# Moving a small copy from VectorE to ScalarE, and the hash and the turn ahead of the transposes on TensorE

### What does this kernel compute?

```python
q_bits = (np.einsum('bhsd,dk->bhsk', q, proj) > 0)      # 6 bits: the hash
k_bits = (np.einsum('bhsd,dk->bhsk', k, proj) > 0)
q_bucket = np.sum(q_bits * powers, axis=-1)
k_bucket = np.sum(k_bits * powers, axis=-1)
mask = q_bucket[:, :, :, None] == k_bucket[:, :, None, :]
scores = scale * np.matmul(q, k.transpose(0, 1, 3, 2))
scores = np.where(mask, scores, -1000000000.0)
scores = scores - np.max(scores, axis=-1, keepdims=True)
attn = np.exp(scores)
attn = attn / (np.sum(attn, axis=-1, keepdims=True) + 1e-09)
out = np.matmul(attn, v)
x = _moe_ref(out, ...)     # gated MLP with spatial mixing
x = _moe2_ref(x, ...)      # layer norm, MLP, residual
```

### What was edited?

On TensorE the transposes of a step move behind the turn and the hash, where a step has one. The copy of a head's sums moves from VectorE to ScalarE, which writes the same tile behind the rounded copies of the first tile of the next head; the last head's copy stands behind ScalarE's last step.

```diff
--- before.py
+++ after.py
@@ -787,7 +787,6 @@
                     if n + 2 < TILES or not last:
                         pe.wait_ge(exp_done, g0 + n + 1)
                         scores((n + 2) % TILES, pair + (n + 2) // TILES)
-                    transposes(g0 + n, n)
                     if n % T == T - 1 and n > T:
                         pe.wait_ge(bits_made, hh0 + n // T + 3 if hashed else HEADS)
                         turn(hh0 + n // T - 1)
@@ -797,6 +796,7 @@
                             pe.wait_ge(rden_copied, hh0 + n // T)
                         pe.wait_ge(qk_in, 32 * (hh0 + n // T + 2))
                         hash_planes(qk_raw)
+                    transposes(g0 + n, n)
                     if last and n >= 3 * HC:
                         if n < TILES - 1:
                             times_v(pair, 2, range(HC * (n % HC), HC * (n % HC) + HC))
@@ -1081,8 +1081,15 @@
                         act.wait_ge(pt_ready, 2 * (g0 + n) + j + 1)
                         rounded(PTh[m][:, HC * j:HC * (j + 1), r * P:(r + 1) * P],
                                 pt(n, j).rearrange("p (k q) -> p k q", k=HC), pt_hi)
+                    if n % T == 0 and n >= T:
+                        copy_sums(hh0 + n // T - 1, (n // T - 1) % 2)
                     if n % T == T - 1 and n > T:
                         copy_turned(hh0 + n // T - 1)
+
+            def copy_sums(hh, s):
+
+                act.wait_ge(exp_done, T * (hh + 1))
+                nc.scalar.activation(sum_copy[s][:, :], sums[:, T * s:T * (s + 1)], ACT.Copy).then_inc(sums_copied, 1)
 
             def copy_turned(hh):
 
@@ -1221,6 +1228,7 @@
             steps(NP - 2, range(T, TILES), True)
             steps(NP - 2, range(TILES, TILES + T), False)
             steps(NP - 1, range(T, TILES), False, last=True)
+            copy_sums(HEADS - 1, 1)
             copy_o(HEADS - 1, 1, LAST_O_BANK)
             act.wait_ge(g_in, 16)
             for b in range(B):
@@ -1307,11 +1315,6 @@
                 nc.vector.tensor_scalar(halves(dst[at, :]), bank[at, to:to + 2, 0:C], lowest[at, :], height[at, :],
                                         ALU.is_ge, ALU.mult).then_inc(first_rows, 1)
 
-            def copy_sums(hh, s):
-
-                nc.vector.tensor_scalar(sum_copy[s][:, :], sums[:, T * s:T * (s + 1)], 1.0, 1.0, ALU.mult,
-                                        ALU.mult).then_inc(sums_copied, 1)
-
             def inverse(hh):
                 dve.wait_ge(den_done, hh + 1)
                 passed(dve)
@@ -1325,8 +1328,6 @@
                     if n + 2 < TILES or not last:
                         maximum(g0 + n + 2, (n + 2) % TILES)
                     pt_lo(g0 + n, n)
-                    if n % T == 0 and n >= T:
-                        copy_sums(hh0 + n // T - 1, (n // T - 1) % 2)
                     if n % T == HC and n > T:
                         inverse(hh0 + n // T - 1)
                     if hashed and n % T == 1:
@@ -1337,7 +1338,6 @@
 
             def finish():
 
-                copy_sums(HEADS - 1, 1)
                 inverse(HEADS - 1)
 
             def statistics(src, t, n, bn_done, mv_done):
```

### What does the profiler show before the change?

The page is one execution under the profiler, slowest core; times in us unless marked ns, Lnnn a source line. Parts: engine busy times, 40 slices in busy tenths (PEclk is TensorE's granted clock), DMA queues, the critical chain, the costliest instruction groups (busy, mean ns, idle before and its releaser), DMA issues.

```text
span 653.6 us, 11799 instructions
## 1 busy us (share of the span) xinstructions
PE 635.9 (97%) x3564; PEld 568.6 (87%) x3564; DVE 457.7 (70%) x877; ACT 321.4 (49%) x690; POOL 366.6 (56%) x343
## 2 busy tenths in 40 slices
PE   7999999999999999999999988999999799999997
PEld 3899998899889989998899977988998689889986
DVE  5989989999999828446455876655556987555534
ACT  2888888888889825113442435223224323232210
POOL 7666788999888426400010353855568757555620
PEclk9999999999999999999999989999999999999999
DMA  6868667576553215300000210321121051211002
GB/s 183 278 183 213 186 168 211 166 208 180 167 157 102 55 50 178 98 0 1 2 0 1 66 65 1 114 80 65 64 65 65 8 216 57 75 65 64 2 1 96
DMA packets 29694, 64.59 MB, mean 99 GB/s; under 512 B 4504, under 2 KB 14232, under 8 KB 29656
## 3 DMA queue, kind: packets, MB, share of 16 engines
q1 hardware_dynamic: 28152, 58.62, 29.7%
q0 software_dynamic: 1344, 5.51, 3.0%
q10 hardware_dynamic: 160, 0.00, 0.0%
HBM read 48.62 MB, written 4.67 MB: 82 GB/s over the span
## 4 chain that ended last, share of the span: by engine, by line
PE 90%; DVE 5%; issue 2%; ACT 1%; DVEq 0%; ACTq 0%
PE bank L709 19%; PE bank L711 19%; PE bank L710 19%; PE bank L760 10%; PE bank L774 5%; PE bank L728 5%; PE bank L776 5%; PE bank L729 5%; PE bank L735 1%; DVE BL L1403 1%; PE bank L901 1%; DVE PTl L1298 0%; DVE negated L1283 0%; DVE S L1430 0%; DVE var L1351 0%
## 5 line engine op out<-in xcount | busy, mean ns | idle before, releaser
L1283 DVE TENSOR_SCALAR_CACHE_REDUCE negated<-bank 128x768 bf16<-128x768 f32 x96 | 91.8, 956 | 18.4 <-PE bank L729 15.0
L1298 DVE SCALAR_TENSOR_TENSOR PTl<-bank,PTh 128x384 fp32r<-128x384 f32 x192 | 97.8, 551 | 3.1 <-ACT PTh L1052 1.9
L1052 ACT ACTIVATE PTh<-bank 128x384 fp32r<-128x384 f32 x192 | 85.4, 493 | 16.1 <-PE bank L760 14.5
L1057 ACT ACTIVATE Pe<-bank,neg_max 128x768 f32<-128x768 f32 x96 | 87.1, 908 | 11.6 <-DVE negated L1283 11.3
L760 PE MATMUL bank<-cst,Pe 128*128 128x128 f32 x576 | 83.5, 278 | 1.1 <-DVE PTl L1298 1.1
L709 PE MATMUL bank<-BH,W1H 128*128 128x384 f32 x224 | 77.2, 345 | 6.7 <-DVE U4s L1434 2.5
L709 PE MATMUL bank<-W2H,Hh 128*128 128x512 f32 x192 | 75.4, 393 | 2.3 <-issue 1.3
L760 PEld LDWEIGHTS bank<-cst,Pe 128*128 128x128 f32 x576 | 65.7, 140 | 12.5 <-DVE PTl L1298 2.7
L710 PE MATMUL bank<-BL,W1H 128*128 128x384 f32 x224 | 76.2, 340 | 0.0
L711 PE MATMUL bank<-BH,W1L 128*128 128x384 f32 x224 | 76.2, 340 | 0.0
L711 PE MATMUL bank<-W2H,Hl 128*128 128x512 f32 x192 | 75.4, 393 | 0.0
(11 more groups left out here) (156 smaller groups left out, 1464.0 us busy)
## 6 DMA issues: line engine op xcount, KB each, us to landing
w_pair<-w_ch SPq DMA_DIRECT2D x16, 1024.0 KB, 4.9
q_raw<-qqT SPq DMA_DIRECT2D x16, 384.0 KB, 3.3
k_raw<-kkT SPq DMA_DIRECT2D x16, 384.0 KB, 3.9
v_raw<-v SPq DMA_DIRECT2D x16, 192.0 KB, 2.8
Xun<-OT SPq DMA_DIRECT2D x32, 96.0 KB, 2.8
Rden<-rden_rows SPq DMA_DIRECT2D x16, 192.0 KB, 3.7
out<-Y SPq DMA_DIRECT2D x12, 256.0 KB, 2.0
qk_raw<-qqT SPq DMA_DIRECT2D x15, 192.0 KB, 3.2
```

The costliest lines, as they stand in the source:

```text
L1057: nc.scalar.activation(Pe[n % 2][:, :].rearrange("p (c n) -> p c n", c=2), bank[:, 2 * (n % 2):2 * (n % 2) + 2, 0:C], ACT.Exp, bias=neg_ma ...
L1283: nc.vector.tensor_scalar(halves(negated[:, :]), bank[:, 2 * (n % 2):2 * (n % 2) + 2, 0:C], -SCALE, NO_MATCH, ALU.mult, ALU.min, accum_out ...
L1298: nc.vector.scalar_tensor_tensor(out=PTl[m][part], in0=pt(n, j).rearrange("p (k q) -> p k q", k=HC), scalar=EVERY_KEY, in1=f32(PTh[m][part ...
```

### How long did it take before?

| | |
|---|---|
| time, median of 3 | 655.47 us (654.57 to 655.48) |
| profiled execution | 655.41 us, span in the profile 653.6 us |
| granted TensorE clock, mean | 0.997 |
| TensorE matmul busy | 635.9 us (97%) |
| TensorE weight load busy | 568.6 us (87%) |
| VectorE busy | 457.7 us (70%) |
| ScalarE busy | 321.4 us (49%) |
| GpSimd busy | 366.6 us (56%) |
| chain that ended last | PE 90%, DVE 5%, issue 2%, ACT 1% |

### What happened to the run time?

Faster: a run takes 0.64% less time than it did.

The changed kernel takes 651.13 us (median of 5, 649.95 to 652.82) against 655.47 us before: 4.34 us less, ratio 0.9936 with a 95% interval of 0.9912 to 0.996. The forecast was 652.3 us with a range of 650.2 to 654.8.

What follows compares the result with a forecast made beforehand. The prediction took TensorE to set the attention's pace; 2.7 us of waits for PTl plus 0.4 us for the copies made 3.1 us less, giving 652.3 us, range 650.2 to 654.8.

Steps and rivals of the forecast that it cites:

- the two other holes of the hash: TensorE, step with the hash: 0.17 us before the hash and 0.31 us behind it stay wherever the hash stands.
- The size of a step: Attention, each step with the hash: hash directly behind the scores fills TensorE's waits of 0.17 and 0.15 us, about 0.32 us less.
- The count: Whole attention: transposes' loads waited 2.7 us for PTl, less than 13 hashes times 0.32 = 4.2 us; 2.7 was taken.
- The copy: Sums' copies leaving VectorE: four or so long ones of about 1.1 us, worth 0.4 us; nothing added on ScalarE.
- the two terms: Attention: 2.7 us from transposes no longer waiting for PTl plus 0.4 us from moving the sums' copies, 3.1 us less.
- The rival to the other side: Late transposes and extra copy delay PTl; next step's transposes wait 0.3 us in 13 heads; about 657 us; slower: 0.08.

### Why was the prediction right, and where its sum was not?

The main cause, first: TensorE sets the pace of the attention, and it stood still twice in every step with the hash, 0.17 + 0.15 us, because VectorE had not yet freed the banks of the transposed blocks (it does so with its PTl instructions, which make the remainder of the transposed blocks). With the hash between the scores and the transposes this wait is filled, and the step takes 2.66 us instead of 2.90. The gain is kept only because VectorE's copy of the sums, which a GpSimd instruction held up in some heads, left at the same time. With the order alone changed the kernel took 654.73 us, with the copy alone moved 654.31 (655.52 before, beside these two), and with both 651.13 against 655.47: 0.8 and 1.2 us in parts, of which the 0.8 can't be told from nothing by the times, and 4.3 together.

- **The direction and the place were right.** The forecast said that the hash fills TensorE's wait in front of the transposes and that the two other holes of the hash stay. The six transposes load in 0.64 us in one piece, and 0.30 us stays behind the hash; the hole ahead of it grew.
- **The size of a step was taken too high.** The saving in a step with the hash was set at 0.32 us, the two waits. The hole in front of the hash grew from 0.17 to 0.25 us, and 0.32 - 0.08 = 0.24 us is what the step lost.
- **The count was taken too low.** For all steps the forecast took 2.7 us, the sum of the waits that the profile puts down to PTl, and not 13 x 0.32 = 4.2. But all 13 steps with the hash were 2.83 to 2.91 us long before. Where the printed wait was missing there was a hole of 0.14 us all the same (a load that ends at 97.17 and the next at 97.31, with no releaser printed). The lengths of the steps show it: 12 of the 13 became shorter by about 0.24 us, 2.9 us in all. The first did not (2.91 us before, 3.02 after), as its hash then waited 0.61 us for a DMA. That 2.7 is near 2.9 is luck: the two errors nearly cancel.
- **The copy was mis-sized.** It was put at 0.4 us, for four long copies, by comparing their heads with the others. With the copy alone moved the kernel took 1.2 us less, and the mean head 13.42 us instead of 13.53. Heads with a copy of 1.14 us became 0.2 us shorter, but most of the others, with one of 0.16 us, did too, by up to 0.1 us.
- **The step that failed is adding the two terms as if each stood alone.** The forecast would have given 652.8 us for the order alone; it took 654.73. VectorE's copy of 128x6 elements starts in four heads while GpSimd makes KL, the remainder of the keys, and is held until that has ended, 1.34 to 1.41 us in the new order. Before, the next maximum came late too, but TensorE was behind anyway by the wait that the hash left unfilled, and the step behind the hash took 2.2 us instead of 2.05. In the new order that slack is gone, TensorE waits 0.62 + 0.15 us for the banks in the step behind, and that step takes 2.7 us. The two parts can be told apart: in those heads this step was the time of the held copy plus 1.07 us before (1.14 and 2.21) and is that time plus 1.30 us in the new order (1.41 and 2.71). So some 0.23 us is the lost slack, as much as the hash step gave up, and the other 0.2 to 0.3 us is a longer hold, as the copy begins nearer to the start of KL. With both moves made and a bn_stats on the same sums added in the same place, that instruction took 0.16 us in every head and the kernel 651.92 us; a tensor_scalar added there instead was held again, 0.80 to 0.92 us in four heads, and the kernel took 651.61 us.
- **The Trainium skill on the hold.** "SBUF — State Buffer", section "Who interferes with whom", says that VectorE and GpSimd share a pair of SBUF ports under an exclusive lock, that tensor_scalar can enter the mode which takes it, and that the one that comes second blocks for the whole instruction of the first. The trace agrees: copies ended at 98.78 us for a GpSimd instruction that ended at 98.74, and at 97.63 for one that ended at 97.60. It says too that ScalarE never waits for another engine's port; the copies on ScalarE that began under the same instruction took 0.22 or 0.23 us, like the others.
- **The total fell in the range partly by luck.** Alone, the new order brought 0.8 us and not 2.7, and the copy 1.2 and not 0.4. The sum of 3.1 us held as well as it did because both moves came in one change; that the second protects the first was not part of it.
- **The rival to the other side didn't happen.** It said that the late transposes make the next ones late, at about 657 us. They don't: the step behind the hash takes 2.05 us. VectorE and ScalarE, idle for 0.65 and 1.03 us in that step before, are idle for nothing and 0.30 us now.

The whole gain stands in the attention. From TensorE's first load of the scores to its first load of the MLP the profiled executions take 232.08 - 11.41 = 220.67 us before and 226.99 - 10.58 = 216.41 us after, 4.3 us less. Eleven heads at 0.34 us make 3.7 of them; most of the rest stands in the head before these and in what follows the last hash, about 0.2 us each. Of the 0.10 us that a head loses behind the hash, some 0.07 stand two steps behind it, in most heads whose copy was short as well (2.25 before, 2.18 after; 2.26 with the order alone). There ScalarE copies the product with V 0.09 us later after the last matmul, and the exponential that TensorE waits for with it. Why it does was not settled.

### What carries over to other kernels?

Where the engine that sets the pace waits for another to free a buffer, put work that is ready in front of the wait; count what it brings by the length of each step, not by the sum of the waits that have a name. Before the hole is filled, ask what else was hiding in it: a delay of another engine that cost little so far may come to the front, and two moves that bring a microsecond each can bring four together. A tiny tensor_scalar between SBUF tiles needn't be tiny on VectorE while a GpSimd tensor_tensor runs (0.16 us alone, up to 1.41 us held): look at the longest of its group, not at the median.

### What did the runs show that was not expected?

- A tensor_scalar over 128x6 elements takes 0.16 us, and up to 1.41 us when it starts under the GpSimd tensor_tensor that makes KL; bn_stats over the same elements, under the same instruction, takes 0.16 us.
- The hash, whose weights take 32 columns, leaves a hole of 0.30 us in front of the next full load, be it of the product with V, of the transposes or of the scores. "TensorEngine Tiling (Array Packing)" of the Trainium skill, section "Key Properties", says that a change of the tiling mode drains TensorE; the holes agree with it, though no run here took the mode alone away.
- The hole ahead of the hash is 0.17 us behind the transposes and 0.25 us behind the scores or the product with V; six transposes load in 0.64 us behind the hash and in 0.76 us behind the scores.
